# Values on two DMA queues and four rounds of exponentials in a row, in the opening of an attention and two-layer feed-forward kernel

**Profile.** How to read it: one execution, slowest core, us unless ns; L and a number is a source line. 1 busy time by engine, 2 the same in 40 slices (tenths; PEclk the granted TensorE clock), 3 DMA queues, 4 the chain that set the end, 5 groups by cost and what they waited for, 6 DMA issues and landing times.

```text
span 1697.5 us, 26601 instructions
## 1 busy us (share of the span) xinstructions
PE 1682.5 (99%) x9293; PEld 1371.2 (81%) x9293; DVE 1158.5 (68%) x1984; ACT 884.4 (52%) x2078; POOL 119.6 (7%) x151
## 2 busy tenths in 40 slices
PE   7999999999999999999999999999999999999999
PEld 6778777777877778788888888888888888888887
DVE  6987666666766666565788666766666766676665
ACT  6776666666666666664666343334343434333333
POOL 4412102020110300000000000000000000000000
PEclk9999999999999999999999999999999999999999
DMA  7633132131313211120233010101010100001000
GB/s 209 170 98 101 35 98 66 46 98 38 111 34 97 66 43 47 32 78 1 99 100 99 1 50 1 50 0 49 0 49 1 36 13 22 27 3 47 0 25 26
DMA packets 91866, 92.01 MB, mean 54 GB/s; under 512 B 9888, under 2 KB 61088, under 8 KB 91808
## 3 DMA queue, kind: packets, MB, share of 16 engines
q1 hardware_dynamic: 85088, 86.01, 16.8%
q10 hardware_dynamic: 6720, 5.24, 1.0%
HBM read 63.96 MB, written 27.26 MB: 54 GB/s over the span
## 4 chain that ended last, share of the span: by engine, by line
PE 97%; DVE 2%; ACT 1%; DMA 0%; issue 0%; SPq 0%; ACTq 0%
PE y_ps L604 46%; PE h_ps L586 46%; PE unit_ps L674 2%; PE unit_ps L632 1%; PE unit_ps L641 1%; PE unit_ps L658 0%; DMA temps<-q_t 0%; DVE w_out_lo L932 0%; DVE g_lo L947 0%; DVE temps L960 0%; DVE temps L957 0%; DVE small L994 0%; PE h_ps L701 0%; PE y_ps L658 0%; ACT arena L811 0%
## 5 line engine op out<-in xcount | busy, mean ns | idle before, releaser
L586 PE MATMUL h_ps<-x_hi,w_in_hi 128*128 128x512 f32 x1152 | 454.7, 395 | 1.3 <-DVE x_lo L1020 1.0
L586 PE MATMUL h_ps<-x_hi,w_in_lo 128*128 128x512 f32 x1152 | 448.9, 390 | 0.0
L586 PE MATMUL h_ps<-x_lo,w_in_hi 128*128 128x512 f32 x1152 | 448.7, 389 | 0.0
L586 PEld LDWEIGHTS h_ps<-x_hi,w_in_hi 128*128 128x128 f32 x1152 | 216.2, 188 | 50.8 <-issue 6.8
L586 PEld LDWEIGHTS h_ps<-x_hi,w_in_lo 128*128 128x128 f32 x1152 | 216.3, 188 | 46.2
L586 PEld LDWEIGHTS h_ps<-x_lo,w_in_hi 128*128 128x128 f32 x1152 | 216.4, 188 | 43.5
L795 ACT ACTIVATE temps<-temps 128x512 f32<-128x512 f32 x144 | 91.1, 633 | 285.6 <-DVE temps L985 285.6
L957 DVE TENSOR_TENSOR temps<-temps,h_ps 128x512 f32<-128x512 f32 x144 | 98.9, 687 | 201.6 <-ACT temps L781 201.4
L604 PE MATMUL y_ps<-g_hi,w_out_hi 128*128 128x512 f32 x576 | 229.2, 398 | 2.8 <-DVE g_lo L947 2.4
L604 PE MATMUL y_ps<-g_lo,w_out_hi 128*128 128x512 f32 x576 | 225.2, 391 | 0.0
L604 PE MATMUL y_ps<-w_out_hi,g_hi 128*128 128x512 f32 x576 | 224.3, 389 | 0.4 <-DVE g_lo L947 0.4
(11 more groups left out here) (139 smaller groups left out, 2119.5 us busy)
## 6 DMA issues: line engine op xcount, KB each, us to landing
arena<-q_t SPq DMA_DIRECT2D x38, 256.0 KB, 3.8
y_t<-y_stage SPq DMA_DIRECT2D x36, 256.0 KB, 2.2
x_raw<-y_t SPq DMA_DIRECT2D x36, 256.0 KB, 3.8
out<-y_stage SPq DMA_DIRECT2D x36, 256.0 KB, 2.1
x_raw<-x_t SPq DMA_DIRECT2D x32, 256.0 KB, 3.7
arena<-k_t SPq DMA_DIRECT2D x14, 576.0 KB, 4.5
arena<-v SPq DMA_DIRECT2D x28, 256.0 KB, 3.8
arena<-w_in SPq DMA_DIRECT2D x16, 256.0 KB, 2.9
```

What stands on the lines that cost most here:

```text
L586: last = pe.matmul(h_ps[:, c % 2, :], w[:, c, k, :], x[:, k, :], start=(k == 0 and i == 0), stop=(k == KB - 1 and i == 2))
```

**Timings so far.**

| what | before |
|---|---|
| median of 3 runs | 1699.89 us |
| profiled execution, own time | 1699.22 us |
| its span in the trace | 1697.5 us |
| TensorE busy | 1682.5 us (99%) |
| VectorE busy | 1158.5 us (68%) |
| ScalarE busy | 884.4 us (52%) |
| TensorE busy, 36 to 60 us | 20.41 of 24 us |
| TensorE busy, 60 to 100 us | 39.70 of 40 us |

**Computes.**

```python
k_p = k.reshape(B, H, Sp, pool, D).mean(axis=3)      # B, H, S, D = 8, 8, 576, 64; pool = 8, Sp = 72
v_p = v.reshape(B, H, Sp, pool, D).mean(axis=3)
scores = scale * np.matmul(q, k_p.transpose(0, 1, 3, 2))
scores = scores - np.max(scores, axis=-1, keepdims=True)
attn = np.exp(scores)
attn = attn / (np.sum(attn, axis=-1, keepdims=True) + 1e-09)
x = np.matmul(attn, v_p)                             # then to 4608 tokens x 512
...
h = x @ w_in1                                        # 512 x 2048
x = (h - np.tanh(h)) @ w_out1                        # 2048 x 512
h = x @ w_in2
x = (h * np.cos(h)) @ w_out2
```

**Patch.** The first values go out as side 0 from the queue of `sync`, between the second and third query slice, and as side 1 from ScalarE's queue, followed there by the rests. ScalarE does four rounds of exponentials without a copy between them; the copies of turned units 0 and 1 are done by VectorE, and ScalarE raises `turned_copied` by two beforehand. VectorE sums half 0 of the values before the first normalisation. TensorE's order becomes turn 0, turn 1, values 0, turn 2, values 1, turn 3, values 2, values 3, and the filler counts between turns change.

```diff
+        first_copied = sem("first_copied")
...
-        BETWEEN = (24, 14, 5)
+        BETWEEN = (24, 10, 8)
...
+        def first_values(eng, a):
+
+            for half in range(2):
+                eng.dma_start(v_first[a * MAIN:(a + 1) * MAIN, half * HALF:(half + 1) * HALF, :],
+                              main_rows(0, a, half)).then_inc(first_loaded[PAIRS + half], 16)
+
+        def load_rest(eng, b):
+
+            for a in range(2):
+                for i in range(SIDE):
+                    eng.dma_start(rest_raw[a * MAIN + i * REST:a * MAIN + (i + 1) * REST, :],
+                                  key_rows(b, a)[MAIN:SP, i, :]).then_inc(rest_loaded, 16)
...
             load_q(0, 0)
             load_q(0, 1)
+            first_values(sp, 0)
             load_q(0, 2)
             load_q(0, 3)
-            first_values()
-            sp.wait_ge(zeroed, 4)
-            load_rest(0)
             load_w(sp, 0, 0)
...
             def values(b, u, s=0):
 
-                pe.wait_ge(turned_copied, UNITS * b + u + 1)
+                if isinstance(b, int) and b == 0 and u < 2:
+                    pe.wait_ge(first_copied, u + 1)
+                else:
+                    pe.wait_ge(turned_copied, UNITS * b + u + 1)
...
             scores(0, 3, 3)
-            turn(0, 0)
-            for u in (1, 2):
+            for u in (0, 1):
                 pe.wait_ge(exp_done, u + 1)
-                keep_busy(att_ps[u][:, 0:P], BETWEEN[u])
+                keep_busy(att_ps[u][:, 0:P], BETWEEN[1 + u])
                 turn(u, u)
             values(0, 0, 0)
+            turn(2, 2)
+            values(0, 1, 1)
             turn(3, 3)
-            values(0, 1, 1)
             values(0, 2, 2)
             values(0, 3, 3)
...
             act.activation(table[:, :], ones[:, 0, :], ACT.Exp)
+            act.sem_inc(turned_copied, 2)
+            act.wait_ge(first_loaded[0], 16)
+            first_values(act, 1)
+            load_rest(act, 0)
             exps(0, 0)
             exps(1, 1)
             exps(2, 2)
-            copy_turned(0, 0)
             exps(3, 3)
-            copy_turned(1, 1)
             copy_turned(2, 2)
             first_x_hi(0)
+            first_x_hi(1)
             copy_turned(3, 3)
-            first_x_hi(1)
...
+            def first_turned(u):
+                dve.wait_ge(turned, u + 1)
+                dve.tensor_copy(probs_t[u].rearrange("p i s -> p (i s)"), att_ps[u][:, 0:BLOCKS * P]
+                                ).then_inc(first_copied, 1)
...
             find_max(2, 2)
+            dve.wait_ge(first_loaded[PAIRS], 32)
+            dve.tensor_reduce(v_main[:, 0:HALF, :], v_first[:, 0:HALF, :].rearrange("p i (q d) -> p i d q", q=POOL),
+                              AX.X, ALU.add).then_inc(first_summed, 1)
             dve.wait_ge(zeroed, 8)
             normalise(0, 0)
             find_max(3, 3)
             normalise(1, 1)
-            dve.wait_ge(first_loaded[PAIRS], 32)
-            dve.tensor_reduce(v_main[:, 0:HALF, :], v_first[:, 0:HALF, :].rearrange("p i (q d) -> p i d q", q=POOL),
-                              AX.X, ALU.add).then_inc(first_summed, 1)
+            first_turned(0)
             normalise(2, 2)
+            first_turned(1)
             normalise(3, 3)
```

More of the change, by code:

```diff
@@ L350, in load_kv @@
                     return
[L351 to L358, removed]
+                load_rest(sp, b)
             def first_keys(j):
                 sp.dma_start(first_k(j), k_t[0][j * P:(j + 1) * P, :]).then_inc(first_loaded[j], 16)
[L364 to L369, removed]
             def store_x(b, u):
```

**Outcome.** Run time stayed within half a per cent, up by 0.24%.

The changed kernel takes 1703.88 us (median of 13 runs, 1702.52 to 1707.61) beside 1700.1 us before (13 runs, 1699.19 to 1701.27): ratio 1.0024, 95% interval 1.0017 to 1.0031. It is 3.8 us slower; 1697.9 us was predicted.

The account below looks back on a forecast made before the run. The start of TensorE's weight matmuls (30.45 us) was taken as the bound: about 3.5 us from ScalarE and the values' wait, less 2.5, plus 1 of clock, makes 2 us earlier: 1699.9 - 2.0 = 1697.9 us, range 1694.9 to 1700.7.

Parts of the forecast that it names:

- The values some 3 us earlier, which frees the value matmuls: First value matmuls, waiting for GpSimd's last product at 22.02 us: values sent from two queues estimated 3 us earlier, ending that wait.
- 1.7 us from ScalarE: ScalarE's four rounds of exponentials: two copies of turned probabilities, 0.84 and 0.90 us, go to VectorE, saving 1.7 us.
- Then VectorE, not ScalarE, sets the pace: Last unit: VectorE's maximum, 1.96 us sum before the first normalisation and two more copies mostly eat ScalarE's saving.
- A megabyte of values, some 3 us: Third query slice, just in time at 9.85 us: queues behind a megabyte of values and comes some 3 us later.
- less 2.5 us: Deduction in the sum for VectorE's added work and the later queries: 2.5 us.
- Closer turns may spare about 1 us of clock: TensorE's clock, 0.53 from 20 to 22 us: turns closer together may spare about 1 us of this.
- The named way to the other side: TensorE starves for the third query at 10 to 13 us, clock falls, fourth maximum late: about 1701 us; slower 0.06.

**Why the prediction was wrong.**

**The main cause.** The values were moved ahead of and beside the query slices, and so TensorE gets the third query slice, and starts the scores of the third unit, 5.4 us later (15.29 us instead of 9.85 us). The chain that ended last runs through that slice: third scores, filler transposes, fourth scores, fourth maximum, normalisation, turns, values. Three timed kernels show that it is the loads. With the loads put back and the new order of the engines kept, the kernel took 1700.7 us beside 1700.46 us before (ratio 0.9999, 0.9990 to 1.0008). With the new loads alone it took 1706.62 us. The changed kernel, which has both, took 1703.88 us beside 1700.1 us. And every variant with values ahead of the slices or on the other queue beside them had its third scores at 14 us or later and lost 3.6 to 6.2 us. In two of these (the late slices sent at the head of the second queue; all loads on one queue with half of the values ahead) VectorE's sum of values, waiting for the values, ended later than the slice; they show the harm of the loads, not of this slice alone.

**The step that failed.** The sum set 2.5 us for the later slice and VectorE's added work against 3.5 us from the values' wait and from ScalarE, plus 1 us of clock. The slice was 5.4 us late at the head of the chain, and the two gains were for the most part not on that chain, as the next paragraphs show.

**How 5.4 us became 3.8 us.** The fourth scores came 7.87 us later (21.15 instead of 13.28 us): 5.44 us for the slice, 0.51 us for the third scores at half the clock, 1.92 us for the 24 fillers at half the clock. From the fourth scores to the first weight matmul the changed kernel took 12.6 us instead of 17.2 us, so 3.3 us were left at that matmul. Of these 4.6 us, 1.0 were won up to the third turn, 2.0 between the third and the fourth turn, where before the clock was at half, and 1.6 behind it. A second fall of the clock near 54 us makes the profiled execution's difference 5.0 us; in the medians it is 3.8 us.

**"The values some 3 us earlier, which frees the value matmuls": right, and not worth 3 us.** They were ready at 19.04 us instead of 22.02 us, but no value matmul began before 25.9 us: the wait that ended last had moved to the scores, some 10 us upstream. And in the kernel before, TensorE stood only 0.63 us directly in front of the first value matmul:

```profile
22.12 0.71 PE L658 MATMUL unit_ps<-arena,v_main 64*64 64x128 f32 x8 [0.63 <-issue]
```

**"1.7 us from ScalarE": not had.** The copies are gone, but the rounds are not in a row: ScalarE stood 2.24 and 3.31 us before the last two rounds. Nor did TensorE wait for ScalarE's last round before: the fourth normalisation ended at 22.10 us, and the fourth turn took it up at 24.04 us. Even with the loads as before the order alone won nothing, since VectorE then waits 2.08 us for values in front of the first normalisation and delays the fourth maximum, before whose round ScalarE stands 2.20 us.

**"Then VectorE, not ScalarE, sets the pace": right where the loads were put back or the clock kept up.** With the loads as before, the chain that ended last ran through VectorE's sum of values and its normalisations. With 32 more fillers it ran through the same sum, behind the late slice: the fourth scores came 1.76 us earlier, the first weight matmul only 0.67 us.

**"A megabyte of values, some 3 us" and "less 2.5 us": the mis-sized term.** A megabyte in 3 us is an estimated 350 GB/s, near the 331 GB/s that the trace before shows from 6 to 8 us, when mostly queries moved. The slice came 5.4 us later, with only half of the megabyte ahead of it on its queue and the other half beside it. Half of it on the same queue ahead of the slice cost 4.9 us, and half of it (with the rests) on the second queue, with the queries first on theirs, 4.2 us. The trace before had a lower rate too: 291 GB/s from 8 to 10 us with queries in flight, 196 GB/s from 10 to 12 us once values flowed.

**"Closer turns may spare about 1 us of clock": had at the turns, and lost ahead of them.** Windows before, then after:

```profile
24.00:26.00 2.00, 2.00 (x23) 1.63 (x23) 1.18 (x3) 1.19 (x2) 0.89 (x2) 0.50 0.00 0
```

```profile
24.00:26.00 2.00, 1.39 (x14) 0.94 (x16) 1.97 (x5) 1.95 (x14) 0.88 (x2) 1.00 0.02 2
```

The clock (the third number from the end) is 1.00 here instead of 0.50, and the first unit's 32 value matmuls take 1.10 us instead of 1.99 us. But it fell at 12 to 14 us instead, in the wait for the slice. That fall is not the main cause: with 32 more fillers in the wait, the three executions with a mean clock of 1.000 took 1701.28 to 1702.55 us, where the kernel before took 1698.67 us in its one execution at that clock.

**The named way to the other side was what happened.** TensorE starved for the third slice, the clock fell, the fillers took 1.7 times as long, the fourth maximum came late. It was put at 1701 us, and "slower" was given 0.06; the starving was 4.6 us long, not the 3 us that were assumed.

**What stays open.** Why the slice is late by 4 to 5 us already with half a megabyte ahead or beside it. At the 196 GB/s of the values half a megabyte is an estimated 2.7 us, and about 1 us is within what two traces with the same loads differ by (9.85 and 10.84 us). No run sent the values in another shape, so rate and order were not parted. In the runs with two queues the first weight loads left earlier too; what they added to the slice's delay there was not parted either.

**What to carry to other kernels.**

Where the DMA engines are already full (a share of 1.05 and more here), a second queue is no second path: ask of every load moved forward which load it pushes back, and who waits for that one. Price the moved bytes at the rate that the trace shows for that very kind of load, not at the best rate nearby. And a wait that is removed late in a chain is worth little if the same edit adds one at its head.

**What the runs showed of the hardware.**

- A load seems to slow the one ahead of it on the same queue: with half of the values directly behind the second query slice on a single queue, that slice's scores began at 11.03 us, and at 10.00 us in the changed kernel, beside 8.94 us before, where the third slice stood there (9.26 us with the loads put back). These are single traces.
- The half clock can come behind short waits of TensorE, and not each time: it came after 2.38 us of idling near 54 us in the changed kernel and after 2.15 us at 20 us in the kernel before, but not after 1.76 us near 50 us there, and not after 2.36 us near 53 us in the changed kernel with 32 more fillers. The times go with it: of 24 runs of the kernel before on one chip, the fastest (1698.35 us) had a mean granted clock of 0.999, the slowest (1703.31 us) 0.996.
